# Neighbour sums of the first three attention steps on TensorE, even tokens scaled on GpSimd, and the values' products apart from the state's

**Profile.** How to read it: one execution, slowest core, us unless ns; L and a number is a source line. 1 busy time by engine, 2 the same in 40 slices (tenths; PEclk the granted TensorE clock), 3 DMA queues, 4 the chain that set the end, 5 groups by cost and what they waited for, 6 DMA issues and landing times.

```text
span 1358.1 us, 33187 instructions
## 1 busy us (share of the span) xinstructions
PE 1342.4 (99%) x12834; PEld 1243.5 (92%) x12834; DVE 851.9 (63%) x1362; ACT 738.1 (54%) x1502; POOL 966.2 (71%) x925
## 2 busy tenths in 40 slices
PE   7999999999999999999999999999999999999999
PEld 6898999999999999998999999999999999999998
DVE  8886656465664656245666666757675666666666
ACT  5655555464555545346555565555655555555552
POOL 6775645464555557388898989887987887877772
PEclk9999999999999999999999999999999999999999
DMA  9431312223131221002101010101030101011001
GB/s 331 128 113 57 113 57 92 78 74 96 57 112 58 92 71 44 13 13 70 37 24 47 24 47 23 47 23 46 24 116 24 47 25 46 24 35 34 23 12 70
DMA packets 42424, 83.72 MB, mean 62 GB/s; under 512 B 5824, under 2 KB 31168, under 8 KB 42304
## 3 DMA queue, kind: packets, MB, share of 16 engines
q1 hardware_dynamic: 42304, 82.01, 18.8%
HBM read 77.28 MB, written 4.72 MB: 60 GB/s over the span
## 4 chain that ended last, share of the span: by engine, by line
PE 93%; DVE 3%; issue 1%; ACT 1%; POOL 1%; DMA 1%; SPq 0%; DVEq 0%; ACTq 0%; POOLq 0%
PE PS L930 30%; PE PS L919 25%; PE PS L825 21%; PE PS L835 11%; PE PS L759 2%; PE PS L792 1%; PE PS L788 1%; DVE KQ L1259 1%; PE PS L771 1%; PE PS L776 0%; PE PS L806 0%; PE PS L801 0%; PE PS L763 0%; ACT QX L1029 0%; DMA KQ<-in_qka 0%
## 5 line engine op out<-in xcount | busy, mean ns | idle before, releaser
L1545 DVE SCALAR_TENSOR_TENSOR acc<-PS,prob,acc 128x384 f32<-128x384 f32 x360 | 221.6, 616 | 208.4 <-PE PS L930 208.4
L1029 ACT ACTIVATE QX<-KQ 48x256 f32<-48x256 f32 x288 | 120.9, 420 | 97.4 <-DVE KQ L1259 81.6
L1161 ACT ACTIVATE mixed<-PS 128x512 f32<-128x512 f32 x192 | 112.7, 589 | 89.8 <-PE PS L919 89.0
L1259 DVE TENSOR_TENSOR KQ<-KQ,TOT 112x512 f32<-112x512 f32 (+1 forms) x126 | 124.6, 1010 | 34.0 <-PE PS L771 18.1
L1386 DVE TENSOR_TENSOR hid<-PS,hid 128x384 f32<-128x384 f32 x96 | 53.2, 554 | 116.9 <-PE PS L825 104.3
L1189 ACT ACTIVATE mixed<-mixed 128x512 f32<-128x512 f32 x192 | 118.4, 617 | 0.0
L1629 POOL TENSOR_TENSOR hs1l<-hid,hs1h 128x384 fp32r<-128x384 f32 x48 | 56.9, 1186 | 69.8 <-ACT hs1h L1048 69.8
L1629 POOL TENSOR_TENSOR hs0l<-hid,hs0h 128x384 fp32r<-128x384 f32 x48 | 56.4, 1176 | 65.9 <-ACT hs0h L1048 65.9
L1188 ACT ACTIVATE H_1h<-mixed 128x512 fp32r<-128x512 f32 x32 | 20.3, 634 | 129.8 <-DVE mixed L1518 129.8
L1044 ACT ACTIVATE hid<-PS 128x384 f32<-128x384 f32 x96 | 47.2, 492 | 60.5 <-PE PS L825 55.7
L1596 POOL TENSOR_TENSOR row<-row 128x384 f32<-128x384 f32 x24 | 24.7, 1030 | 74.0 <-DMA V<-in_v 74.0
(11 more groups left out here) (536 smaller groups left out, 5002.8 us busy)
## 6 DMA issues: line engine op xcount, KB each, us to landing
row<-in_rows SPq DMA_DIRECT2D x24, 768.0 KB, 4.4
KQ<-in_qka SPq DMA_DIRECT2D x24, 672.0 KB, 4.8
rawA<-in_w SPq DMA_DIRECT2D x32, 384.0 KB, 3.0
rawB<-in_w SPq DMA_DIRECT2D x32, 384.0 KB, 3.2
V<-in_v SPq DMA_DIRECT2D x24, 384.0 KB, 4.9
out_y<-acc SPq DMA_DIRECT2D x24, 192.0 KB, 2.6
raw<-in_w_gate SPq DMA_DIRECT2D x3, 768.0 KB, 14.5
raw<-in_w_val SPq DMA_DIRECT2D x3, 768.0 KB, 12.4
```

Of the source, the lines that this page charges most:

```text
L1029: done = nc.scalar.activation(QX[p][rows, :, g, :].rearrange("d a (n t) -> d a n t", t=2 << level), right, ACT.Copy)
L1161: nc.scalar.activation(mixed[:, COPIED[g], :], PS[:, hidden_banks[HIDDEN[g]], :], ACT.Copy).then_inc(copied, 1)
L1259: dve.tensor_tensor(x, x, y, ALU.mult).then_inc(kq_ready[p], 1)
L1545: dve.scalar_tensor_tensor(out=to, in0=result, scalar=weight, in1=to, op0=ALU.mult, op1=ALU.add).then_inc(acc_ready, 1)
```

**Old kernel.**

- profiled execution: 1359.95 us, span 1358.1 us
- TensorE busy over the span: 1342.4 us (99%)
- granted TensorE clock: 1.000

**Reference program.**

```python
def _attn_ref(q, k, v, alpha):              # B=4, H=8, S=768, D=48
    for t in range(S):
        state = alpha[:, :, t, :, None] * state + np.einsum('bhd,bhe->bhde', k[:, :, t], v[:, :, t])
        y[:, :, t] = np.einsum('bhd,bhde->bhe', q[:, :, t], state)
    return y

def _moe_ref(x, w_gate, w_val, w_out):      # x 3072 x 384, hidden 1536
    gate = 1.0 / (1.0 + np.exp(-(x @ w_gate)))
    return gate * (x @ w_val) @ w_out

def _moe2_ref(x, domain_probs, w1, w2):     # 4 experts, hidden 1024
    p = domain_probs / (domain_probs.sum(-1, keepdims=True) + 1e-09)
    for e in range(E):
        out += p[:, e:e + 1] * (np.maximum(x @ w1[e], 0.0) @ w2[e])
    return out
```

**Patch.** For the first three steps only:

- The sums for a token and its neighbour are made by tiny matmuls with a two-column matrix of ones (SUMS) from products that GpSimd forms in the layout of keys and queries; ScalarE copies them out. VectorE's three sums and the load of the row layout (768 KB a step) are gone.
- Decays, and queries with keys, come in two transfers. GpSimd scales the even tokens of steps 1 and 2 (VectorE those of step 0); ScalarE copies the odd keys.
- The values' products are a task of their own (VALUES) ahead of the state's products, which add to them. TensorE's order at the end is VALUES 0, TRK 1, STATE 0, ..., STATE 1, VALUES 1, YOUT 1, VALUES 2, YOUT 2, and then the three transposes of outputs; the outputs have three buffers.
- The first gate product multiplies the high parts of x first and waits for the low parts only after six matmuls.

```diff
 FIRST = []
 for n in range(LEVELS + STEPS_T - 1):
     FIRST += [(LVL, j, n - j) for j in range(STEPS_T) if 0 <= n - j < LEVELS]
+    if 2 <= n < 2 + STEPS_T:
+        FIRST.append((SUMS, n - 2, 0))
     if n == LEVELS - 1:
         FIRST.append((TRK, 0, 0))
     if n == LEVELS:
-        FIRST += [(STATE, 0, 0), (TRK, 1, 0), (YOUT, 0, 0)]
-FIRST += [(STATE, 1, 0), (YOUT, 1, 0), (TRX, 0, 0), (YOUT, 2, 0), (TRX, 1, 0), (TRX, 2, 0), (TRK, 2, 0), (STATE, 2, 0)]
+        FIRST += [(VALUES, 0, 0), (TRK, 1, 0), (STATE, 0, 0)]
+FIRST += [(STATE, 1, 0), (VALUES, 1, 0), (YOUT, 0, 0), (YOUT, 1, 0), (VALUES, 2, 0), (YOUT, 2, 0), (TRX, 0, 0), (TRX, 1, 0),
+          (TRX, 2, 0), (TRK, 2, 0), (STATE, 2, 0)]
+FIRST_BANKED = [task for task in FIRST if task[0] != YOUT]
...
+                if is_first(i, sc):
+                    sp.dma_start(A[p][0:R].rearrange("r a t -> r (a t)"), qka[sc][:, 2 * PAIRS * C:]).then_inc(step_in[p], 16)
+                    sp.dma_start(raw_of(sc).rearrange("r s t -> r (s t)"), qka[sc][:, 0:2 * PAIRS * C]).then_inc(first_raw_in[sc], 16)
+                    return
...
-                for to, x in ((row_of(i, sc), rows), (V[buffer_of(i, sc)], v)):
+                for to, x in ((row_of(i, sc), rows), (V[buffer_of(i, sc)], v))[int(is_first(i, sc)):]:
...
-            load_rows(0, 0)
-            load_rows(0, 1)
...
                 if n == 0:
                     sp.dma_start(ident[:], eye).then_inc(const_in, 16)
-                    load_rows(0, 2)
+                    for j in range(STEPS_T):
+                        load_rows(0, j)
...
+                elif kind == SUMS:
+                    pe.wait_ge(heads_ready, 3)
+                    pe.wait_ge(products_ready, per_step(i, sc, 1, 1))
+                    for w, x in enumerate((raw_of(sc)[:, 1], shifted_of(sc))):
+                        for a in range(PAIRS):
+                            at = w * H + 2 * a
+                            mm = pe.matmul(bank[:, at:at + 2], x[:, a * C:(a + 1) * C], heads_of[0:R, :], start=True, stop=True)
+                    mm.then_inc(sums_done, 1)
...
+                elif kind == VALUES:
+                    pe.wait_ge(rect_kept[p], per_level(i, sc, LEVELS - MASKED - 1, LEVELS - MASKED))
+                    pe.wait_ge(*rows_landed(i, sc))
+                    for h in range(H):
+                        for mine in (slice(0, HC), slice(HC, C)):
+                            mm = pe.matmul(bank[mine, h * D:(h + 1) * D], AT[p][:, h, mine], V[p][:, 0, h * D:(h + 1) * D],
+                                           start=h == 0, stop=not chunk, skip_group_check=True)
+                    if not chunk:
+                        mm.then_inc(y_done, 1)
+                elif kind == YOUT and not base:
+                    if not chunk:
+                        return
+                    pe.wait_ge(kq_ready[p], per_level(i, sc, LEVELS - 1))
+                    pe.wait_ge(state_ready, per_state(i, sc, 0))
+                    for a in range(PAIRS):
+                        for mine in (slice(0, HC), slice(HC, C)):
+                            mm = pe.matmul(bank[mine, a * 2 * D:(a + 1) * 2 * D], KQ[p][0:R, 0, a, mine], state_of(i, sc - 1)[0:R, a, :],
+                                           start=False, stop=True, skip_group_check=True)
+                    mm.then_inc(y_done, 1)
...
                     wait_count(pe, sig_ready if kind == "gate" else h_ready, per_tile(i, tc, FC1, f))
+                    products = [(n, w, x) for n in range(KD) for w, x in SPLITS]
                     if f == 0 and kind == "gate":
                         pe.wait_ge(xh_ready, per_tile(i, tc, STEPS_T, STEPS_T))
-                        pe.wait_ge(xl_ready, per_tile(i, tc, STEPS_T, STEPS_T))
-                    for n in range(KD):
-                        for w, x in SPLITS:
-                            mm = pe.matmul(PS[:, bank, 0:T1], W[w][:, n, f * P:(f + 1) * P], xT[p][x][:, n, :],
-                                           start=(n == 0 and (w, x) == SPLITS[0]), stop=(n == KD - 1 and (w, x) == SPLITS[-1]))
+                        products.sort(key=lambda product: product[2])
+                    for at, (n, w, x) in enumerate(products):
+                        if f == 0 and kind == "gate" and products[at - 1][2] == 0 and x == 1:
+                            pe.wait_ge(xl_ready, per_tile(i, tc, STEPS_T, STEPS_T))
+                        mm = pe.matmul(PS[:, bank, 0:T1], W[w][:, n, f * P:(f + 1) * P], xT[p][x][:, n, :],
+                                       start=at == 0, stop=at == len(products) - 1)
                     mm.then_inc(done, 1)
...
+                elif kind == SUMS:
+                    if sc > 1:
+                        act.wait_ge(near_part, per_step(i, sc - 2, 2, 2))
+                    act.wait_ge(sums_done, per_step(i, sc, 1, 1))
+                    nc.scalar.activation(near[sc % 2][:].rearrange("p w h -> p (w h)"), bank[:, 0:2 * H], ACT.Copy).then_inc(near_ready, 1)
...
                 if level == 0:
+                    if is_first(i, sc) and sc:
+                        act.wait_ge(even_scaled, sc)
                     act.wait_ge(prep_ready, per_step(i, sc, 1, 1))
...
             high_after = {(LVL, 2, 5): (3,), (TRX, 0, 0): (4,)}
+            def copy_odd_keys(sc):
+
+                act.wait_ge(first_raw_in[sc], 16)
+                nc.scalar.activation(KQ[sc][0:R, 1].rearrange("r a t -> r (a t)")[:, 1::2], raw_of(sc)[:, 1, 1::2], ACT.Copy).then_inc(k_copied, 1)
+
             act.wait_ge(step_in[0], 16)
             nc.scalar.activation(Kn[0:R, 0, 0:1], A[0][0:R, 0, 0:1], ACT.Sigmoid)
+            copy_odd_keys(0)
             spread_heads(0, 0, 0)
+            copy_odd_keys(1)
             spread_heads(0, 1, 0)
...
                 if t == (LVL, 0, 0):
+                    copy_odd_keys(2)
                     spread_heads(0, 2, 0)
...
-                    dve.tensor_tensor(even, even, a, ALU.mult)
+                    if is_first(i, sc):
+                        dve.wait_ge(first_raw_in[sc], 16)
+                    if not is_first(i, sc):
+                        dve.tensor_tensor(even, even, a, ALU.mult)
+                    elif sc == 0:
+                        dve.tensor_tensor(even, raw_of(sc)[:, :, 0::2], a, ALU.mult)
                 else:
                     dve.wait_ge(tot2_ready, per_step(i, sc, 1, 1))
                     odd = KQ[p][0:R, 0].rearrange("r a t -> r (a t)")[:, 1::2]
-                    dve.tensor_tensor(odd, odd, tot_of(i, sc, 2)[0:R].rearrange("r a m -> r (a m)"), ALU.mult).then_inc(prep_ready, 1)
+                    dve.tensor_tensor(odd, raw_of(sc)[:, 0, 1::2] if is_first(i, sc) else odd,
+                                      tot_of(i, sc, 2)[0:R].rearrange("r a m -> r (a m)"), ALU.mult).then_inc(prep_ready, 1)
...
-                    wait_count(dve, trx_done, sc - 1 if is_first(i, sc) else per_step(i, sc, 1, 0))
+                    wait_count(dve, trx_done, 0 if is_first(i, sc) else per_step(i, sc, 1, 0))
...
-            sums_after = {(LVL, 0, 3): 0, (LVL, 0, 4): 1, (LVL, 2, 4): 2}
...
-                if t in sums_after:
-                    near_sums(0, sums_after[t])
...
-            near_products(0, 0)
-            near_products(0, 1)
+            for sc in range(STEPS_T):
+                nc.gpsimd.memset(shifted_of(sc)[:, 0::2], 0.0)
+
+            def scale_even(sc):
+
+                pool.wait_ge(step_in[sc], 16)
+                pool.wait_ge(first_raw_in[sc], 16)
+                even = KQ[sc][0:R].rearrange("r s a t -> r s (a t)")[:, :, 0::2]
+                a = A[sc][0:R].rearrange("r a t -> r (a t)").rearrange("r (k s) -> r s k", s=2)
+                nc.gpsimd.tensor_tensor(even, raw_of(sc)[:, :, 0::2], a, ALU.mult).then_inc(even_scaled, 1)
+
+            def shifted_products(sc):
+
+                odd, a = shifted_of(sc)[:, 1::2], A[sc][0:R].rearrange("r a t -> r (a t)")[:, 1::2]
+                if sc == 0:
+                    pool.wait_ge(prep_ready, 1)
+                nc.gpsimd.tensor_tensor(odd, raw_of(sc)[:, 0, 1::2], a, ALU.mult).then_inc(shifted_ready, 1)
+                pool.wait_ge(shifted_ready, 2 * sc + 1)
+                nc.gpsimd.tensor_tensor(odd, odd, raw_of(sc)[:, 1, 0::2], ALU.mult).then_inc(shifted_ready, 1)
+
+            def own_products(sc):
+
+                pool.wait_ge(k_copied, sc + 1)
+                pool.wait_ge(shifted_ready, 2 * sc + 2)
+                if sc:
+                    pool.wait_ge(even_scaled, sc)
+                nc.gpsimd.tensor_tensor(raw_of(sc)[:, 1], raw_of(sc)[:, 0], raw_of(sc)[:, 1], ALU.mult).then_inc(products_ready, 1)
+
+            shifted_products(0)
+            scale_even(1)
+            own_products(0)
+            scale_even(2)
+            shifted_products(1)
+            own_products(1)
+            shifted_products(2)
+            own_products(2)
             high_raw1(0)
             near_terms(0, 0)
             low_raw1(0)
             near_terms(0, 1)
```

(47 more changed lines are left out.)

**Outcome.** Run time went up by 0.86%.

The changed kernel takes 1372.55 us (median of 6 runs, 1366.69 to 1373.2) against 1359.78 us: ratio 1.0086, 95% interval 1.0071 to 1.0101, so 12.8 us slower. Its profiled execution took 1371.35 us.

A forecast was written before the change was run, and what follows sets the result against it. Bound: the first feed-forward product's start (43.91 us), with TensorE all but full afterwards. Gains 1.1 and 0.6 us, less the longer 3.7 us way to the gate, net 0.6; plus 0.3: 1359.95 - 0.9 = 1359.05 us, range 1356.8 to 1360.5.

The forecast's parts named there:

- a gain of 0.8 us: 20 to 31 us: the first of two neighbour sums leaving a full VectorE gains about 0.8 us; the second counts nothing.
- a late weight split on GpSimd: Before the gate: GpSimd, adding the last neighbour terms after step 0's output, splits value weights late; slower kernel, chance 0.05.
- Until 14 us: Start to 14 us: VectorE loses two even scalings of about 0.7 us; preparing the first step earlier gains about 0.3 us.
- At 31 us: Start to 31 us: the earlier first step and the first neighbour sum off VectorE together gain 1.1 us.
- The tail: Last outputs: values' products fill TensorE's waits for the state, no transpose between outputs 1 and 2; 0.6 us more gained.
- The rounding between the output copies: Output products to gate: ScalarE's 1.48 us weight rounding now delays the gate; 3.7 us against 2.6 before.
- The forecast gain of 0.9 us: Whole kernel: net gain 0.6 us at the gate plus 0.3 us from earlier step 3 load and weights.

**Why the prediction was wrong.**

**Main cause.** The neighbour sums on TensorE. The change added 24 small matmuls there, 128 weight columns and 2 moving columns each, in three groups of 2 us. With 21 of the 24 left out the kernel took 1362.2 us (1.0008 to 1.0027 of before) against 1372.55 (1.0071 to 1.0101): 10.4 of the 12.8 us. Eight such matmuls in each of the same places of the kernel before, with nothing else of the change, brought its clock down too (1370.7 us). They do two things:

- They take time on an engine that had none to spare. From the first group to the transposition of step 0's keys, TensorE took 12.3 us without them and 18.1 us with 9 idle matmuls of 128 moving columns (the dense form) in place of 7 of the 8 in each group, at a clock of 1.00; at the end 1362.2 against 1369.5 us. The dense form is some 1.3 us more work than the small matmuls are at full clock.
- They bring the granted clock down from 2.4 to 1.2 GHz. The clock fell 1.7 us into the first group, and the same stretch took 25.9 us. The Trainium skill (TensorE: Matmul & The Clock Gate, What's actually happening) says the clock follows how busy TensorE has been. Here the profile counts it 100% busy in every microsecond from 16 us until after the fall, so busy time as a profile counts it did not hold the clock.

How the end divides between the two is not settled. Three readings:

- The dense form lies 3.0 us under the changed kernel (intervals overlap), which counts its 1.3 us of extra work against the clock.
- The changed kernel's own six executions do the same work. The one with a mean clock of 0.996 took 1366.69 us, the five with 0.990 to 0.993 took 1371.35 to 1373.2 us: the kernel was 5.9 us under its median with some 8 to 16 us less at half clock (an estimate from the mean clocks and the span).
- The order that puts idle matmuls between the small ones, which held the clock at 1.00 through the three groups, took 1365.6 us, 6.9 us less, and 1363.4 us, 9.2 us less, in its one run with a mean clock of 1.000. But it also ran the level products more tightly.

An estimate from the last two: the clock carries some 6 to 9 of the 12.8 us. These are single runs, and the dense form has a counterexample, since its run with the lowest mean clock, 0.997, was its fastest (1367.2 us).

**The step that failed.** The prediction took the sums off VectorE for a gain of 0.8 us and named the copies that ScalarE gets in return, but had no term for what TensorE gets: it charged the 24 matmuls nothing, and it held the clock at 1.00 without saying so. The one way to a slower kernel that it named, a late weight split on GpSimd, is not what happened: the kernel was already 11.9 us late when step 0's keys were transposed (42.80 against 30.94 us), before that split. TensorE was busy 4.96 and 4.29 of 5 us in 20 to 30 us. Some of that is idle matmuls, but those stayed in the change, and the sums came on top. Their cost could have been read before the run: a level's products, 16 entries of 64 weight columns, took 0.69 us, so 16 of 128 columns come to some 1.4 us by weight columns alone, three times over; it was 2 us each. The Trainium skill (TensorE: Matmul & The Clock Gate, LDWEIGHTS) says a load takes the time of its columns whatever the rows, about 0.11 us for 128 as an estimate from its formula. The trace comes near that at full clock, 16 entries in 1.95 us, 0.12 us each; at half clock it has 3.57 us, 0.22 us each, and for 64 columns 0.04 us against the formula's 0.05, so there the measurement decides.

**Until 14 us: 0.3 us ahead.** It was 1.16 us by the two profiles: VectorE's update after level 1 of step 0 ran at 12.85 instead of 14.01 us. But one profile a side can't size it: three more profiles with the code of before up to there have 13.29, 13.63 and 14.20 us, four more with the changed kernel's 12.84, 12.84, 12.86 and 13.51 us. By the means it is some 0.8 us, more than forecast. The 3.36 us of warm-up matmuls belong to that one execution too: the other three had the same 14 entries in 1.83, 1.83 and 2.97 us, with no wait of VectorE for TensorE at this update. In the changed kernel it waited 0.62 us. TensorE stood idle there, 1.4 us, because ScalarE waited for GpSimd's scaling of step 1. The gap was tested as a rival cause of the falling clock, and falls: shortened to 0.99 us by idle matmuls it gained nothing (1374.9 us), with the sums left out the clock held through a gap of 1.44 us, and with small matmuls alone added to the kernel before (16 in each place) the clock fell with no such gap.

**At 31 us: 1.1 us ahead.** With the sums left out, step 0's keys are transposed at 29.90 instead of 30.94 us, 1.04 us ahead, and at 29.20 us in the same code with only a later rounding moved. From VectorE's update after level 1 to there it is 16.39 and 16.36 us, against 16.93 before: this part gained some 0.55 us, not 0.8, and the rest is the earlier start. All of it is only there without the sums' matmuls.

**The tail: 0.6 us from values' products that fill the wait for the state.** It didn't come. With the sums left out, the output products end near 41.2 us, not 39.6, as late as before (41.3). Step 1's values' products use the bank that step 0's output leaves, VectorE reads that output only after state 1, and TensorE waits 1.45 us for it. The prediction left this wait for the bank out.

**The rounding between the output copies: 3.7 us from products to gate instead of 2.6.** The mechanism was right and the size near: from the transposes to the gate 3.35 us, and 2.08 us with the rounding moved away. With it moved, the kernel without sums took 1359.8 instead of 1362.2 us, but at an undisturbed clock both take the same, so its effect on the end stays open.

**The rest of the change.** Without the sums' matmuls it is slower than before by 1.1 to 3.7 us (the interval of the ratio), and equal (1359.3 to 1360.3 us) in the three of ten runs with a clock of 1.000. The forecast gain of 0.9 us shows in neither. Where the seven others lost the clock isn't known; in profiles of three other variants it fell for about 3 us behind TensorE's idle stretches near 12 us and between 32 and 44 us.

**What to carry to other kernels.**

Before work is moved to TensorE because its matmuls are tiny, count weight columns, not moving columns, and ask whether the idle matmuls that the engine runs there will really make room: those stay in the program unless they are taken out. A group of matmuls of 128 weight columns and 2 moving ones keeps TensorE busy in the profile and still lets its clock fall: put dense matmuls between them, and read the granted clock in stretches of a microsecond around every group whose form is new. A new task in a ring of PSUM banks inherits the wait of the task five places ahead; look up who empties that bank and when.

**What was not expected of the hardware.**

- Groups of 8 matmuls of 128 weight columns by 2 moving columns brought the clock from 1.00 to 0.50 while TensorE was 100% busy; 9 matmuls of 128 moving columns in the same places of the kernel before kept it at 1.00.
- The same 8 small matmuls with 7, 9 and 4 dense ones between them (first, second, third group) kept it at 1.00 through all three groups.
- A level product of 16 entries took 0.69 us at full clock and 1.12 at half, a group of 16 small entries 1.95 and 3.57 us.
